# Stationary operands of two GEMMs moved off the 512-byte grid in SBUF

## The diff under test

Unused space of 256 bytes in each partition is put ahead of w1_ops and another 256 bytes behind it, and 128 bytes ahead of hh_hi, taken off the padding behind first_sum. Pieces of w1_ops then begin 256 bytes past a multiple of 512 bytes, pieces of hh_hi and hh_lo 128 bytes past one. last_sum and first_sum move by 128 bytes too; every other tensor of the two GEMMs keeps its place on the grid.

```diff
+        sb("ops_shift", [P, 64])
         w1_ops = sb("w1_ops", [P, PRODUCTS, 2, 2, 2 * P], F32R)
+        sb("ops_shift_end", [P, 64])
         diff_sb = sb("diff_sb", [P, 2, HALF_F])
...
+        sb("hh_shift", [P, 32])
         hh_hi = sb("hh_hi", [P, FC // 2, 2 * SIDE], F32R)
         hh_lo = sb("hh_lo", [P, FC // 2, 2 * SIDE], F32R)
         last_sum = sb("last_sum", [P, 2, SIDE])
         first_sum = sb("first_sum", [P, 2, SIDE])
-        sb("hh_pad", [P, 2 * FC * BLOCK - 2 * FC * SIDE - 4 * SIDE])
+        sb("hh_pad", [P, 2 * FC * BLOCK - 2 * FC * SIDE - 4 * SIDE - 32])
```

## The computation

```python
# attention: batch 2, 8 heads, 768 positions, head_dim 64, 8 global keys, window 96
x = softmax(mask(scale * q @ k.T - slope * dist)) @ v     # -> [1536, 512]
# first mixture, E = 8: P from 8 rounds of row and column normalisation
for e in range(8):
    out += P[:, e:e+1] * (np.maximum(x @ w1[e], 0.0) @ w2[e])
# second mixture on that output, E = 4: p = probs / row sums
for e in range(4):
    out2 += p[:, e:e+1] * (np.maximum(out @ w1b[e], 0.0) @ w2b[e])
```

## Baseline

| | |
|---|---|
| median of 3 runs | 1637.09 us (1636.86 to 1637.37) |
| the profiled execution's own time | 1638.6 us |
| its span in the profile | 1636.7 us |
| TensorE matmul (PE) busy | 1615.9 us, 99% |
| TensorE weight load (PEld) busy | 1434.1 us, 88% |
| VectorE (DVE) busy | 1048.8 us, 64% |
| GpSimd (POOL) busy | 759.1 us, 46% |
| ScalarE (ACT) busy | 677.6 us, 41% |
| PE's share of the chain that ended last | 94% |
| mean granted TensorE clock | 0.996 |

### Its profile

One profiled execution on the slowest core, in us unless ns is written; L12 is line 12 of the kernel. 1 busy time (PEld: TensorE's weight loads), 2 busy tenths in 40 slices (PEclk: granted clock), 3 DMA queues, 4 the chain that ended last, 5 costly groups with the idle time before them and its releaser, 6 DMA issues.

```text
span 1636.7 us, 24923 instructions
## 1 busy us (share of the span) xinstructions
PE 1615.9 (99%) x8423; PEld 1434.1 (88%) x8423; DVE 1048.8 (64%) x1717; ACT 677.6 (41%) x1371; POOL 759.1 (46%) x475
## 2 busy tenths in 40 slices
PE   6999999999999999999999999999999999999999
PEld 4787778998898899899899899889889989989988
DVE  7777677566566456876556556678655668655653
ACT  4655423344344344344334334435434434433432
POOL 3334205346455455554544634645544454454461
PEclk8999999999999999999999999999999999999999
DMA  5543301221221212212122122122121213212211
GB/s 161 149 120 120 111 1 53 77 78 51 77 71 57 77 59 70 74 55 78 53 76 77 51 77 77 51 77 73 57 78 52 77 53 112 81 53 77 77 52 39
DMA packets 70926, 121.13 MB, mean 74 GB/s; under 512 B 5824, under 2 KB 18112, under 8 KB 70848
## 3 DMA queue, kind: packets, MB, share of 16 engines
q1 hardware_dynamic: 69760, 118.02, 22.5%
q10 hardware_dynamic: 1088, 2.10, 0.5%
HBM read 116.96 MB, written 3.15 MB: 73 GB/s over the span
## 4 chain that ended last, share of the span: by engine, by line
PE 94%; DVE 4%; issue 0%; ACT 0%; DMA 0%; DVEq 0%; SPq 0%
PE y_ps L904 11%; PE y_ps L903 11%; PE h_ps L902 11%; PE y_ps L902 11%; PE h_ps L903 11%; PE h_ps L904 11%; PE x_ps L903 4%; PE x_ps L904 4%; PE x_ps L902 4%; PE pt_ps L904 2%; PE s_ps L904 2%; PE pt_ps L903 2%; PE s_ps L903 2%; PE pt_ps L902 2%; PE s_ps L902 2%; PE x_ps L638 1%
## 5 line engine op out<-in xcount | busy, mean ns | idle before, releaser
L1311 POOL TENSOR_TENSOR w_lo<-stage,w_hi 128x1024 fp32r<-128x1024 f32 x88 | 223.3, 2559 | 422.4 <-ACT w_hi L1306 422.4
L1292 POOL TENSOR_TENSOR w_ops<-stage,w_ops 128x512 fp32r<-128x512 f32 x176 | 264.9, 1515 | 308.1 <-ACT w_ops L1287 308.1
L1662 DVE SCALAR_TENSOR_TENSOR hh_lo<-work,hh_hi 128x384 fp32r<-128x384 f32 x264 | 280.0, 1061 | 72.2 <-ACT hh_hi L1590 37.8
L904 PE MATMUL y_ps<-w_hi,hh_lo 128*128 128x512 f32 x704 | 276.3, 392 | 0.0
L903 PE MATMUL y_ps<-w_lo,hh_hi 128*128 128x512 f32 x704 | 275.7, 392 | 0.0
L902 PE MATMUL y_ps<-w_hi,hh_hi 128*128 128x512 f32 x704 | 274.5, 390 | 0.0
L1558 ACT ACTIVATE work<-h_ps 128x384 f32<-128x384 f32 x88 | 43.3, 492 | 484.9 <-PE h_ps L904 484.9
L902 PE MATMUL h_ps<-x_sums,w_ops 128*128 128x384 f32 x528 | 176.7, 335 | 0.0
L903 PE MATMUL h_ps<-x_sums,w_ops 128*128 128x384 f32 x528 | 176.7, 335 | 0.0
L904 PE MATMUL h_ps<-x_sums,w_ops 128*128 128x384 f32 x528 | 176.5, 334 | 0.0
L1683 DVE SCALAR_TENSOR_TENSOR acc<-y_ps,gate,acc 128x512 f32<-128x512 f32 x112 | 84.0, 750 | 116.1 <-PE y_ps L904 115.5
(11 more groups left out here) (221 smaller groups left out, 3609.2 us busy)
## 6 DMA issues: line engine op xcount, KB each, us to landing
stage<-moe_w SPq DMA_DIRECT2D x88, 1024.0 KB, 5.0
v_sb<-v_windows SPq DMA_DIRECT2D x24, 256.0 KB, 3.3
k_raw<-k_twice SPq DMA_DIRECT2D x24, 256.0 KB, 2.9
k_sb<-k_windows SPq DMA_DIRECT2D x12, 256.0 KB, 2.8
q_raw<-q_twice SPq DMA_DIRECT2D x24, 128.0 KB, 3.2
result<-acc SPq DMA_DIRECT2D x12, 256.0 KB, 2.0
stage<-moe_w SPq DMA_DIRECT2D x4, 512.0 KB, 5.5
stage<-moe_w ACTq DMA_DIRECT2D x4, 512.0 KB, 4.5
```

The source lines that it names most:

```text
L904: return pe.matmul(dst, w_lo, m_hi, start=False, stop=last, skip_group_check=adds_on)
L1292: pool.tensor_tensor(w1_op(i, 1), RAW_OPS[i], w1_op(i, 0).bitcast(F32), ALU.subtract).then_inc(ops_done, 1)
L1311: pool.tensor_tensor(lo, raw, hi.bitcast(F32), ALU.subtract).then_inc(w2_done, 1)
L1662: dve.scalar_tensor_tensor(quarter(hh_lo, g, f, side), source, 0.0, quarter(hh_hi, g, f, side).bitcast(F32), ALU.max, ALU.subtract).then_i ...
```

## Measured

New time over old: 1.0083, so slower.

The changed kernel takes 1651.40 us (median of 4, 1650.81 to 1652.69) against 1637.11 us before: a ratio of 1.0083, 95% interval 1.0071 to 1.0095. The same instructions run in the same numbers, at the same granted clock (0.996). Part 1 of the page after the change (busy us, share of the span, instructions) has only TensorE grown, its matmuls by 13.3 us and its weight loads by 3.4 us, in a span that is 12.2 us longer; ScalarE, VectorE and GpSimd stand as before to 0.2 us.

The account below looks back on a forecast made before the run. The prediction took TensorE to bound the kernel, busy 99% of the span; with no gain from the new addresses and side effects off the path, the sum was no change: 1637 us, 1606 to 1652 in 8 cases of 10.

Parts of the forecast that it names:

- TensorE's rhythm is all that counts: Both GEMMs: TensorE busy 99% of the span, no row waits for data, so only the matmul start-to-start interval counts.
- nothing would be earned: Gate matmuls with weights off the grid, 233 ns each, no less than the second GEMM's: 128 or 256 bytes bought nothing.
- the whole prize: Both GEMMs: about 12.8 ns a matmul left over beyond its columns, some 88 us, the only time the change could earn from.
- The sum is no change: Whole kernel: no gain from the new addresses and side effects off the path; chance of the same time 0.49.
- The slower rival: Second GEMM: 48 of 72 output matmuls per half rise from 226.7 to 233 ns, 14 us, to 1651 us; slower 0.22.
- GpSimd and ScalarE, which write the moved tensor, are off the path: Writers of the moved tensor: side effects cost nothing; GpSimd idles 308 us waiting for ScalarE before one group of writes.

## Afterwards

### Why the prediction was wrong

The main cause: matmuls follow one another more slowly when the stationary and the moving operand of a GEMM begin 128 bytes apart modulo 512, whichever of the two is moved. In the second GEMM the stationary operand is hh_hi and hh_lo, and the moving one w2_hi and w2_lo; the change moved the first pair by 128 bytes and left the second. With hh_hi and hh_lo alone put 128 bytes off the grid, the kernel took 1652.4 us against 1638.3; with w2_hi and w2_lo moved along by the same 128 bytes it took 1639.0. In the change a 512-column matmul of the second GEMM starts 232.5 ns after the one before it and not 226.7, measured in the 48 matmuls that end each half (the quiet stretch).

- **That TensorE's rhythm is all that counts: right.** The busy time of ScalarE, VectorE and GpSimd moved by no more than 0.2 us, and the distances between matmul starts explain 14.0 of the 14.3 us.
- **That nothing would be earned: right, for the offsets tried.** The roughly 12.8 ns that each matmul takes beyond its columns were the whole prize. At 256 bytes both GEMMs kept their times to within the interval (1638.4 us with w1_ops alone moved and 1638.6 with hh_hi and hh_lo, against 1638.3), and at 128 bytes both lost. Whether another distance would earn something was not tried.
- **That nothing would be lost ("The sum is no change"): wrong, and this is the step that failed.** The prediction put the price of the new addresses at nothing. It read six matmuls of the gate, whose weights (wg_parts) lie off the grid beside an x on it, as a test that came out blank, because their 233 ns were no less than the second GEMM's. But the second GEMM ran at 226.7 ns in its quiet stretch, so the row showed no gain beside a possible loss of 6 ns: absence of gain was taken for absence of cost. Nor does the row isolate an address. The gate's eight matmuls begin at 198.60 us, two for each place of the weights, so the six from 199.15 to 200.55 us are those at 192, 256 and 320 bytes, and none of the six is at 128. The two at 256 bytes take 0.47 us, 235 ns each, though 256 bytes is free in both GEMMs; and the six matmuls of the first expert right behind, from 200.55 us on, with both operands on the grid, take 1.39 us, 232 ns each. The trace of the kernel before has these starts:

```profile
198.60 0.48 PE L1058 MATMUL s_ps<-x_hi,wg_parts 128*128 128x512 f32 x1
...
199.62 0.40 PE L1058 MATMUL s_ps<-x_hi,wg_parts 128*128 128x512 f32 x1
...
200.09 0.40 PE L1058 MATMUL s_ps<-x_hi,wg_parts 128*128 128x512 f32 x1
...
201.94 0.40 PE L902 MATMUL y_ps<-w_hi,h_hi 128*128 128x512 f32 x1
```

  In place of nothing, the runs show 5.8 ns a matmul in the quiet stretch and 14.1 us in all for hh_hi and hh_lo moved alone.
- **The slower rival: its end was right, its premise was not.** The prediction's way to a slower kernel let the 48 quiet matmuls of each of the 44 halves rise from 226.7 to the gate's 233 ns, 14 us, to 1651 us. They did rise, to 232.5 ns. But the 6.6 ns came from a row that the address doesn't explain, so that its size fits is luck. Averaged over all halves the 48 went from 226.9 to 232.4 ns, 11.7 us; the 12 output matmuls ahead of them from 230.1 to 232.1, 1.0 us; and the 12 first-GEMM matmuls that alternate with output matmuls before that from 174.1 to 177.0, 1.6 us. Being off the grid is not what costs: 256 bytes off is free, and 128 bytes off is free when both operands are.
- **That GpSimd and ScalarE, which write the moved tensor, are off the path: right.** With w1_ops alone 256 bytes off the kernel took 1638.4 us.

The Trainium skill, in "SBUF — State Buffer" under "Who interferes with whom", gives TensorE two independent SBUF read ports, one for the moving operand and one for the weight load, and says that it never waits on anyone. By that the change would have been free. The traces differ: with its two operands 128 bytes apart, a matmul of the second GEMM started about 6 ns later, and the measurement decides.

What remains open: why 128 bytes and not 256. The weight load of the next matmul runs while the present one streams, so the two reads overlap in time, and a clash of the two by address would fit. That is argued, not shown; the profile has no row on it.

### What to carry to other kernels

Where TensorE is the bound and a weight load runs under every matmul, the place in SBUF of one operand relative to the other can be worth some per mille (5 to 9 here, in one kernel with fp32r operands). Keep their distance at 0 or 256 modulo 512 bytes, the two that cost nothing here; and when a tensor is moved, move its partner with it. Small tensors allocated ahead of the large ones set this distance unnoticed, so pad behind them. When a row of the kernel before is used as a test of a change, compare it with undisturbed rows of the same operation: a row that shows no gain can still be showing a loss.

### What was not expected of the hardware

- The cost is nearly the same whichever operand is moved: +14.1 us with the weights 128 bytes on, +14.8 us with the moving operand 128 bytes on. Counted from the moving operand to the weights, those distances are 128 and 384 modulo 512; since both cost, and 0 and 256 are free, all points fit a pattern that repeats every 256 bytes. Other distances were not measured.
- The cost is not a fixed price for each weight load: 2.3 ns a matmul on average (2.9 in the stretch shown) with 384 moving columns and 5.8 ns with 512, though the weight loads are alike (188 ns).
- Averaged by position over the 39 halves whose last 60 matmuls run without interruption, the loss isn't even. With the weights moved, every seventh matmul of the quiet stretch takes about 241 ns, wherever it falls among the operands, and the others 228 to 233; with the moving operand moved, about 237 and 229 ns alternate. Before the change all lie between 225 and 228 ns. With w1_ops 128 bytes off, about every fifth matmul of the first GEMM takes 181 ns.
- With hh at 128 bytes, the 12 first-GEMM matmuls that alternate with output matmuls took about 3 ns longer (174 to 177 ns), which is the 1.5 us in the first GEMM. With w2 moved along they stayed at 177 ns, while the 12 output matmuls among them fell from 231.5 to 230.0 ns and the 12 behind them from 230.1 to 227.0. So with both operands moved this stretch lost 1.7 us and earned 2.4 us against the kernel before. The cause of either was not separated.
